# Six buffers instead of three for the first twelve down factors, and an input load one pair later

## The edit

The first twelve down factors (n < 12) take turns in six buffers instead of three; the later ones keep three. The three new buffers, at columns 3072 to 4607 of `plain_mem`, lie on the memory that `sums` uses for the up factors, so VectorE waits for the last stores out of them before it writes `sums` again, in pair c = 4. Every wait on a store counts the uses of its buffer by `down_uses`. The two loads of the next tile's input, for w = 1, move from pairs c = 1 and 2 to c = 2 and 3.

```diff
--- before.py
+++ after.py
@@ -183,6 +183,13 @@
     STEPS_DONE = {step: n + 1 for n, step in enumerate(
         step for stage in range(3 * PER + 1) for step in down_steps(stage))}
 
+    def down_at(n):
+        return n % 6 if n < 12 else n % 3
+
+    def down_uses(n, b):
+
+        return sum(down_at(i) == b for i in range(n))
+
     def stages(k, place):
 
         stage = 4 * (k - PER - 1) + place
@@ -251,7 +258,7 @@
         parts_two = [split_mem[:, at + 4 * TILE * n:at + 4 * TILE * (n + 1)].rearrange("p (n w t) -> p w n t", n=2, w=2)
                      for at in (14336, 20992) for n in range(2)]
         total = [plain_mem[:, at:at + 3 * HALF] for at in (4608, 7424, 10624, 11392)]
-        down_part = [plain_mem[:, at:at + 512] for at in (7936, 10624, 11136)]
+        down_part = [plain_mem[:, at:at + 512] for at in (7936, 10624, 11136, 3072, 3584, 4096)]
         last_piece = [plain_mem[:, at:at + 512] for at in (8576, 9088, 9600, 10112, 5760, 7424)]
         down_sum = [plain_mem[:, at:at + HALF] for at in (11648, 11904)]
         rows_out = [plain_mem[:, at:at + 512] for at in (5760, 7424, 7936, 10624, 11136, 11648)]
@@ -336,7 +343,7 @@
         down_made = sem("down_made")
         down_hi = sem("down_hi")
         last_here = [sem(f"last_here{n}") for n in range(6)]
-        sums_kept = [sem(f"sums_kept{b}") for b in range(3)]
+        sums_kept = [sem(f"sums_kept{b}") for b in range(6)]
         plain_kept = [sem(f"plain_kept{j}") for j in range(3)]
         w_here = [sem(f"w_here{n}") for n in range(RING)]
         s_sums = sem("s_sums")
@@ -692,7 +699,7 @@
 
                 sp.wait_ge(down_made, STEPS_DONE["low", (m, j)])
                 n = 4 * m + j
-                sp.dma_start(down_factors[m, (2, 6, 4, 1)[j]], down_part[n % 3]).then_inc(sums_kept[n % 3], 16)
+                sp.dma_start(down_factors[m, (2, 6, 4, 1)[j]], down_part[down_at(n)]).then_inc(sums_kept[down_at(n)], 16)
 
             def load_down(q):
 
@@ -709,7 +716,7 @@
                         sp.wait_ge(rows_done, 2 * NOB)
                 if v == 0 and i in (2, 6, 4, 1):
                     n = 4 * c + (2, 6, 4, 1).index(i)
-                    sp.wait_ge(sums_kept[n % 3], 16 * (n // 3 + 1))
+                    sp.wait_ge(sums_kept[down_at(n)], 16 * down_uses(n + 1, down_at(n)))
                 sp.dma_start(w_ring[q % RING].bitcast(F32), down_factors[c, i]).then_inc(w_here[q % RING], 16)
 
             def next_down(q):
@@ -734,8 +741,8 @@
                     m = k - PER + (1 if k < K_V - 3 else 2)
                     load_last(2 * m)
                     load_last(2 * m + 1)
-                if 1 <= c < 3 and 1 <= w < NW - 1:
-                    load_x2(w + 1, c - 1)
+                if 2 <= c < 4 and w == 1:
+                    load_x2(2, c - 2)
                 for q in range(7):
                     for n in made_beside(k, q):
                         keep_made(n)
@@ -1394,9 +1401,9 @@
 
                 n = 4 * m + j
                 act.wait_ge(down_made, STEPS_DONE["sum", (m, j)])
-                if n >= 3:
-                    act.wait_ge(sums_kept[n % 3], 16 * (n // 3))
-                act.activation(down_part[n % 3][:, 0:HALF].bitcast(F32R), down_sum[j == 1], ACT.Copy).then_inc(down_hi, 1)
+                if down_uses(n, down_at(n)):
+                    act.wait_ge(sums_kept[down_at(n)], 16 * down_uses(n, down_at(n)))
+                act.activation(down_part[down_at(n)][:, 0:HALF].bitcast(F32R), down_sum[j == 1], ACT.Copy).then_inc(down_hi, 1)
 
             def down_highs(k, place):
                 for stage in stages(k, place):
@@ -1433,8 +1440,8 @@
                             act.wait_ge(made_stored[b], 16 * made_so_far(NI, b))
                     else:
                         act.wait_ge(kept, 160)
-                        for b in range(3):
-                            act.wait_ge(sums_kept[b], 16 * len(range(b, 4 * PER, 3)))
+                        for b in range(6):
+                            act.wait_ge(sums_kept[b], 16 * down_uses(4 * PER, b))
                 act.activation(rows_out[a], rows_bank[a][:, :], ACT.Copy).then_inc(rows_act, 1)
 
             def early_exponents(j, half):
@@ -1997,7 +2004,7 @@
 
             def down_low_step(m, j):
 
-                part = down_part[(4 * m + j) % 3]
+                part = down_part[down_at(4 * m + j)]
                 dve.wait_ge(down_hi, 4 * m + j + 1)
                 dve.tensor_tensor(part[:, HALF:2 * HALF].bitcast(F32R), down_sum[j == 1], part[:, 0:HALF],
                                   ALU.subtract).then_inc(down_made, 1)
@@ -2195,6 +2202,9 @@
                 if new:
                     factor_low(1, 5)
                     factor_low(1, 6)
+                if c == 4:
+                    for b in range(3, 6):
+                        dve.wait_ge(sums_kept[b], 16 * down_uses(4 * PER, b))
                 if 4 <= c < 7:
                     factor_sum(2, c - 4)
                 down_stage(k, 1)
```

## The program it belongs to

```python
B, H, S, D = 4, 8, 576, 64            # 2304 tokens, d_model 512, d_ff 2048
scores = where(0 <= i - j < 64, q @ k.T / sqrt(D), -1e9)
x = softmax(scores) @ v               # -> (2304, 512)
h = x @ w_in_a;  x = (s * relu(h)**2 + b) @ w_out_a
h = x @ w_in_b;  out = (max(h, 0) + alpha * min(h, 0)) @ w_out_b
```

## Baseline

| | |
|---|---|
| measured time | 842.01 us |
| profiled execution, its own time | 841.06 us |
| its span | 839.1 us |
| TensorE busy | 826.1 us (98%) |
| VectorE busy | 583.7 us (70%) |
| ScalarE busy | 453.8 us (54%) |
| granted TensorE clock | 1.0 (mean) |
| HBM read, written | 136.59 MB, 55.05 MB |

### Its profile

One profiled execution on the slowest core, in us unless ns is written; L12 is line 12 of the kernel. 1 busy time (PEld: TensorE's weight loads), 2 busy tenths in 40 slices (PEclk: granted clock), 3 DMA queues, 4 the chain that ended last, 5 costly groups with the idle time before them and its releaser, 6 DMA issues.

```text
span 839.1 us, 16564 instructions
## 1 busy us (share of the span) xinstructions
PE 826.1 (98%) x5894; PEld 786.2 (94%) x5894; DVE 583.7 (70%) x1388; ACT 453.8 (54%) x1072; POOL 14.7 (2%) x30
## 2 busy tenths in 40 slices
PE   8999999999999999999999989999999999999998
PEld 7999999999999999999999978878899999999998
DVE  6777676668667466666679667888666777666664
ACT  7666565565565344544446433334476676566663
POOL 5100000000000000000000000000000000000000
PEclk9999999999999999999999999999999999999999
DMA  6754358876454632787867797887999788888453
GB/s 234 264 156 153 110 207 286 287 219 250 147 182 139 219 121 76 250 272 260 284 218 246 237 339 250 287 278 227 295 378 308 249 250 262 279 271 248 148 173 129
DMA packets 110080, 192.72 MB, mean 230 GB/s; under 512 B 11056, under 2 KB 37168, under 8 KB 110000
## 3 DMA queue, kind: packets, MB, share of 16 engines
q1 hardware_dynamic: 110000, 191.68, 69.5%
HBM read 136.59 MB, written 55.05 MB: 228 GB/s over the span
## 4 chain that ended last, share of the span: by engine, by line
PE 88%; DVE 6%; DMA 2%; issue 1%; ACT 1%; SPq 1%; DVEq 0%; POOL 0%; ACTq 0%
PE hid L934 23%; PE hid L866 16%; PE acc L896 16%; PE acc L1008 6%; PE acc L1025 5%; PE acc L960 5%; PE acc L985 2%; PE bank_x L1052 2%; PE bank_x L1043 2%; DMA down_scratch<-plain_mem 1%; PE bank_y L1008 1%; PE bank_x L1008 1%; PE bank_y L964 1%; PE bank_x L964 1%; DVE plain_mem L1912 1%
## 5 line engine op out<-in xcount | busy, mean ns | idle before, releaser
L934 PE MATMUL hid<-split_mem 128*128 128x384 f32 x1302 | 252.5, 336 | 5.8 <-ACT plain_mem L1330 3.9
L934 PEld LDWEIGHTS hid<-split_mem 128*128 128x128 f32 x1302 | 222.3, 188 | 16.2 <-issue 11.2
L866 PE MATMUL hid<-split_mem 128*128 128x384 f32 (+2 forms) x780 | 147.2, 337 | 0.0
L896 PE MATMUL acc<-split_mem,w_out 128*128 128x384 f32 x768 | 145.1, 337 | 0.0
L866 PEld LDWEIGHTS hid<-split_mem 128*128 128x128 f32 x780 | 133.3, 188 | 2.5 <-issue 2.4
L896 PEld LDWEIGHTS acc<-split_mem,w_out 128*128 128x128 f32 x768 | 133.1, 188 | 1.2 <-issue 0.2
L960 PE MATMUL acc<-split_mem,w_out 128*128 128x512 f32 x192 | 68.7, 391 | 0.0
L1682 DVE SCALAR_TENSOR_TENSOR plain_mem<-plain_mem,consts 128x384 f32<-128x384 f32 x64 | 39.5, 618 | 37.2 <-ACT plain_mem L1230 36.7
L1417 ACT ACTIVATE split_mem<-plain_mem 128x384 fp32r<-128x384 f32 x64 | 33.7, 526 | 52.0 <-DVE plain_mem L1912 50.9
L1881 DVE TENSOR_TENSOR plain_mem<-hid,plain_mem 128x384 f32<-128x384 f32 x72 | 40.0, 556 | 31.0 <-ACT plain_mem L1330 15.2
L1230 ACT ACTIVATE plain_mem<-hid 128x384 f32<-128x384 f32 x64 | 31.2, 488 | 50.8 <-PE hid L866 50.0
(11 more groups left out here) (163 smaller groups left out, 1255.8 us busy)
## 6 DMA issues: line engine op xcount, KB each, us to landing
split_mem<-factors_scratch SPq DMA_DIRECT2D x224, 256.0 KB, 3.8
w_out<-down_scratch SPq DMA_DIRECT2D x112, 256.0 KB, 3.1
factors_scratch<-plain_mem SPq DMA_DIRECT2D x88, 256.0 KB, 2.7
plain_mem<-in_qk SPq DMA_DIRECT2D x15, 640.0 KB, 5.3
plain_mem<-in_v SPq DMA_DIRECT2D x18, 512.0 KB, 4.2
down_scratch<-plain_mem SPq DMA_DIRECT2D x32, 256.0 KB, 3.0
plain_mem<-in_w_in_a SPq DMA_DIRECT2D x24, 256.0 KB, 3.3
factors_scratch<-split_mem SPq DMA_DIRECT2D x24, 256.0 KB, 3.3
```

The source lines that it names most:

```text
L866: mm = pe.matmul(hid[f % 2][:, at], w_in[:, f, wi, dc, :], x[t % 2][:, xi, dc, at], start=(dc == 0 and n == 0), stop=(dc == ND - 1 and n = ...
L896: mm = pe.matmul(acc[dc][:, 0:TILE], w_out[:, wi, f, dc * 128:(dc + 1) * 128], g[:, f % 2, gi, :], start=(f == 0 and n == 0), stop=(f == N ...
L934: mm = pe.matmul(product_bank(k, n)[:, 0:TILE], ring[k % 2][:, n, wi, cc * 128:(cc + 1) * 128], xc[n][:, xi, cc * TILE:(cc + 1) * TILE], s ...
```

## Timing with the edit

About level: a run takes 0.49% less time than it did.

The kernel after the change takes 837.80 us (median; 837.07 to 839.11), against 841.97 us before in the same rounds: a ratio of 0.9951, 95% interval 0.9935 to 0.9968, so 4.1 us less, and by the interval 2.7 to 5.5 us. A second kernel with the same effect (experiment 2) does, just barely, with a gain of 3.1 to 5.1 us. The profiled execution took 837.07 us, with a span of 835.1 us and a mean granted clock of 1.0.

What follows compares the result with a forecast made beforehand. The prediction took TensorE to bound the kernel, busy 98% of the span. It subtracted one 2.94 us idle stretch from 842.01, counting all else as nothing, for 839.1 us, between 838.3 and 840.5.

Steps and rivals of the forecast that it cites:

- What bounds the kernel: TensorE, busy 98% of the span at a granted clock of 1.0; the change can return only the little it idles.
- down factor 6: ScalarE's copy at line 1399 waits 4.88 us, to 498.96, for factor 3's store; six buffers remove the wait.
- a buffer that was never used: With six buffers factor 6 was to get such a buffer, so its wait goes whatever the load does.
- TensorE's 2.94 us: TensorE's idle stretch before 499.90, ended by ScalarE's partial-sum copy at line 1330; claimed to close whole.
- The wait at factor 3: ScalarE's wait of 1.96 us at 486.96; claimed to go, but no TensorE gap follows it, so worth nothing.
- the stall at factor 22: TensorE's 0.99 us idle before 550.08; past the twelfth factor, still on three buffers, so claimed to stay.
- The moved loads: Two input loads move by one pair, where factors 4 to 14 find a buffer freed long ago; counted as nothing.
- VectorE's new wait: In the fifth pair, for stores issued about a pair earlier; counted as nothing.
- The sum, 842.01 - 2.94: Time before less the one TensorE idle stretch near 500 us, giving 839.1 us.

Runs made afterwards that it cites:

- experiment 2: Against the kernel after the change: the six buffers kept, both input loads put back in the pairs of before; 837.89 us, ratio 0.9951 to the kernel before.

## Afterwards

### Why the forecast had the cause right and the size too small

**What bounds the kernel, and what the change removes: right.** The forecast said that TensorE sets the time, and that ScalarE, whose copies TensorE waits for, was held up at down factor 6 (the seventh of the 32 weight sums that it writes at line 1399) by the store of factor 3 out of the same buffer. Other buffers would end that. The main cause of the measured gain is this one wait. With a fourth buffer for factor 6 alone the kernel took 838.88 us against 842.03, which is two thirds of the gain by the middle values (2.7 us, interval 1.7 to 3.7); with all six buffers and the loads left in place it took 837.89 us, a ratio of 0.9951, exactly that of the full change; and with three buffers but the two input loads cut from 768 to 64 KB each, 838.04 us, since the store is then back in time.

**How it removes the wait: right in the outcome, off in two details.** The forecast gave factor 6 a buffer that was never used. It gets factor 0's, whose store had been issued 16 us before. And it had ScalarE reach the copy nearly 5 us earlier, with ample room over TensorE's 2.94 us. Behind the store stood another wait, for VectorE's sum, of which 1.64 us are left. So ScalarE came just 3.24 us earlier in the profiled pair, and TensorE needed 3.09 of them. That the gap closed whole was right by 0.15 us, which is luck.

**The wait at factor 3 and the stall at factor 22: right.** Of ScalarE's 1.96 us wait at factor 3 only 0.26 us went, as VectorE's sum comes little earlier than the store, and that gave nothing. TensorE's 0.99 us at factor 22 stayed, with 1.02 us; in the other traces it is 0.43 to 1.90 us.

**The moved loads and VectorE's new wait count as nothing: right beside six buffers.** The full change and the six buffers alone differ by 0.1 us, and neither trace shows VectorE waiting for a store. The forecast's reason, that factors 4 to 14 find a free buffer, is borne out: with three buffers the moved loads cost over 5 us (847.65 us). A load then stands in front of factor 8's store as well, factor 11 waits for that, and TensorE gets a second stall of 2.89 us. The move itself brought no gain that any run shows.

**The sum, 842.01 - 2.94: the step that failed.** The forecast priced the stall by the idle time of one profiled execution. The mechanism held; this term was too small, 2.94 us where 4.1 us were measured, for two reasons.

First, a stall costs a little more than its idle time: between two marks of the two traces it was worth 3.09 us for 2.94 us of idle time, because without a stall the next matmuls start before the profile has the last ones end.

Second, and this looks like the larger part, the stall often brings the clock down with it. The profiled execution, 841.06 us, lost nothing to the clock. In another execution of the kernel before, a stall of 3.14 us was followed by a granted clock of 0.57 over 4 us, and the same matmuls took 6.50 us in place of 4.96, so 1.54 us were lost. Of 41 executions of the kernel before in the rounds of the experiments, 25 had a mean clock of 0.998 or less, with a median of 842.27 us; the 16 above it had 841.04 us. The median that the sum started from, 842.01 us, thus most likely holds such losses already, though its three executions have no clock on record. Of 11 executions with six buffers (the full change and the buffers alone) just 1 was at 0.998 or less, and the other 10 had a median of 837.80 us; with the stall removed in the other two ways it was 3 of 13. Where the clock stays up the gain is thus 841.04 - 837.80 = 3.2 us, about what the stall is worth between marks. The other 0.9 us is about what the clock would give: an estimate from these counts is (25/41 - 1/11) x 1.5 = 0.8 us. It is no more than that, as no run changed the clock alone, and the executions with a low clock may have had longer stalls too. Within the profiled pair the 4.0 us difference of the spans has another make-up: 0.63 us of it were there at the start of the kernel and are chance, 3.09 us are the stall, and the other 0.3 us came behind it.

The Trainium skill, in "TensorE: Matmul & The Clock Gate", section "Part 1: The HAM clock gate (the "warmup" mystery)", lists two states of TensorE's clock, 1.2 and 2.4 GHz. The traces agree: behind a stall of 4.54 us, where the granted clock was 0.57 over 4 us, six products took 2.26 us in place of 1.21, nearly twice as long. The same section of the Trainium skill says that one and the same kernel shows 6, 11 or 14 slow matmuls at its start, from run to run. Here the like is seen in mid-run: behind a stall of 2.89 us six products took 2.26 us (granted clock 0.63 over 4 us), behind one of 2.94 us they took 1.30 (granted clock 1.00).

**Why a store takes 7.6 us.** The store of 256 KB was issued 0.9 us after a load of 768 KB on the same queue, and landed 7.6 us later; with the load cut to 64 KB it took 4.8 us at most. That the DMA engines were busy does not explain it. Their share was 0.97 to 1.07 in each 4 us stretch from 488 to 500 us, but 0.90 to 1.04 with the small load, and 0.80 to 0.98 with the loads moved and three buffers, where the store took 9.3 us. The Trainium skill, in "DMA: Bandwidth & Descriptors", section "Two DMAs through the same engine are not ordered", says that within one queue of one DMA engine descriptors start in order. The run with 64 KB loads agrees with that, but does not prove that the order is what matters here, for no run put the full load behind the store.

### What to carry to other kernels

When a small stall of TensorE is removed, price it by its idle time as the least, and look for a lower granted clock in the few us right behind it, in more than one execution; compare the profiled execution's time with the median before the sum starts from either. When a wait is removed, look for the next one behind it: here 1.64 of ScalarE's 4.88 us stayed. A buffer that comes free by a store is only as early as what stands in front of the store in the issuing queue, so look there before adding buffers: here six buffers and a smaller transfer bought the same thing. Moving a large load by one stage puts it in front of other stores; check whose.

### What the runs showed of the hardware that was not expected

Whether the clock falls does not follow from the length of one stall alone. It stayed at 1.00 behind stalls of 2.94 and 1.70 us, fell to 0.57 over 4 us behind one of 3.14 us, and fell behind one of 1.90 us in an execution whose earlier stall of 1.37 us had left it alone. The four falls in the traces were alike: in each the clock lacks 1.7 us over the next 4 to 8 us, and the same matmuls took 1.35 to 1.56 us longer.

The stall's size follows the landing of one store, and that varied between executions of one and the same kernel: 1.37, 2.94 and 3.14 us. With the loads moved and three buffers it was 4.54 us, though a load of the same size stood in front of the same store as before, and the store took 9.3 us from issue to landing. Why that one took longer to move was not found out.
